# Another prologue for a clustered attention and two feed-forward layers: one-hot rows of head 0 without DMA, a growing lookahead, heads 2 and 3 prepared in the loop

### Which function is being tuned?

```python
q_assign = argmax(einsum('bhsd,hcd->bhsc', q_n, c_n), axis=-1)   # 16 clusters per head
k_assign = argmax(einsum('bhsd,hcd->bhsc', k_n, c_n), axis=-1)
mask = q_assign[:, :, :, None] == k_assign[:, :, None, :]
scores = where(mask, scale * q @ k.T, -1e9)
attn = softmax(scores)
x = (attn @ v)                       # as (1536, 512)
g = P(h) / (Q(h) + 1e-6), h = x @ w_in;  x = g @ w_out     # first layer
g = h - tanh(h),          h = x @ w_in;  out = g @ w_out   # second layer
```

### Which lines change?

The diff, by parts:

- The centroids' load is issued by ACT. POOL makes only the high half of head 0's q, DVE its low half (low_first). The centroid arithmetic on DVE is shorter and comes after the two low halves.
- TensorE starts with WARM = 8 matmuls of the identity with itself, whose result is overwritten.
- ACT copies all four banks of head 0, then the centroid table in one copy.
- Head 0's one-hot rows are written by DVE beside 64 zero columns into a buffer of the probabilities (hot0_nat), transposed by TensorE in twelve transposes of 80 columns, so that they arrive on rows 64 to 79 of PSUM, and copied from there into qk_b, the queries' by ACT, the keys' times -2^100 by DVE. The six DMAs of head 0 fall away.
- Head 1's one-hot rows go the usual way through POOL, with HOT(1) in step 1. SIM(1) is done in two halves around head 0's transposes.
- Only tiles 0 and 1 are scored ahead of the loop; steps 4 and 5 score two tiles each, so that from step 6 on four tiles are ahead as before. The exponentials follow (EXPS_AT).
- (2,K1), SIM(2) and HOT(2), and all units of head 3, are placed by hand in steps 0 to 7; (4,Q0) stays in step 7, now after values.
- SP: v of head 1 moves to step 0, the coefficients to step 1, the four weight chunks to steps 7, 19, 31 and 43. In each step `early_at` comes ahead of values, `late_at` behind it.

```diff
+    WARM = 8
         FIRST_UNITS = [(0, Q0, "s0a"), (0, Q1, "s0b"), (0, K0, "s1a"), (0, K1, "s1b"), (0, SIM, "pv"),
-                       (1, Q0, "pt0"), (1, Q1, "pt1"), (1, K0, "pr"), (1, K1, "s0b"), (0, HOT, "s0a"),
-                       (1, SIM, "pv"), (2, Q0, "pt0"), (2, Q1, "pt1"), (2, K0, "pr"), (2, K1, "s1b")]
+                       (1, Q0, "pt0"), (1, Q1, "pt1"), (1, K0, "pr"), (1, K1, "s0a"), (1, SIM, "pv"),
+                       (2, Q0, "pr"), (2, Q1, "pv"), (2, K0, "pr"), (2, K1, "pv"), (2, SIM, "pv")]
...
+        for k, units in {0: [(2, K1)], 3: [(3, Q0)], 4: [(3, Q1)], 5: [(2, HOT), (3, K0)], 6: [(3, K1)],
+                         7: [(3, SIM)]}.items():
+            early_at[k] = units
+        late_at[1], late_at[7] = [(2, SIM), (1, HOT)], [(4, Q0)]
...
+        SCORES_AT = {0: [2], 1: [3], 2: [4], 3: [5], 4: [6, 7], 5: [8, 9]}
+        SCORES_AT |= {k: [k + LOOK] for k in range(T, TILES - LOOK)}
+        EXPS_AT = {0: [1], 1: [2], 2: [3], 3: [4], 4: [5, 6], 5: [7, 8]}
+        EXPS_AT |= {k: [k + LOOK - 1] for k in range(T, TILES - LOOK + 1)}
...
+        hot0_sim, hot0 = (s_ps[0][:, 1, at:at + 2 * T * C].rearrange("p (t c) -> p t c", c=C) for at in (0, 2 * T * C))
+        hot0_nat = [probs[i][:, :].rearrange("p (t x) -> p t x", x=P) for i in (1, 2)]
...
 @@ SyncE @@
-            spread_hot(0)
-            for c in range(PRELOAD):
-                load_weights(c)
+                if k % 12 == 7 and k // 12 < PRELOAD:
+                    load_weights(k // 12)
...
 @@ POOL @@
-            split_q(0)
+            for i in range(2):
+                pool.memset(hot0_nat[i][:, :, 0:D], 0.0).then_inc(hot0_zero, 1)
+            pool.wait_ge(q_in[0], 16)
+            hi_of(nq[:, :, 0:D].bitcast(F32R), raw_q[0][:, :].rearrange("p (t d) -> p t d", t=T)).then_inc(q_hi_first, 1)
             split_q(1)
             split_k(1)
-            split_v(0)
             split_q(2)
             split_k(2)
+            rank_hot(1)
+            split_v(0)
...
 @@ ACT @@
+            act.dma_start(cent[:, :], cent_rows).then_inc(small_in, 16)
...
+            for half in range(2):
+                act.wait_ge(hot0_t, half + 1)
+                act.activation(qk_b[0][D:D + C, 0, half * HALF:(half + 1) * HALF], s_ps[1][D:D + C, half, 0:HALF],
+                               ACT.Copy).then_inc(hot0_q, 1)
+            copy_unit(2, Q0)
             exp_tile(0)
-            exp_tile(1)
-            copy_unit(1, HOT)
-            exp_tile(2)
+            copy_unit(2, Q1)
+            copy_unit(2, K0)
...
 @@ DVE @@
+            def head_0_hot():
+                dve.wait_ge(prep_done, prepared(0, SIM))
+                link(dve.tensor_reduce(hot0_sim, pv_ps[:, 0:HALF].rearrange("p (t j c) -> p t c j", j=2, c=C),
+                                       AX.X, ALU.add))
+                dve.sem_inc(sim_read, 1)
+                dve.wait_ge(rank_ready, C)
+                rank_first(hot0_sim, hot0)
+                dve.tensor_tensor(hot0_nat[0][:, :, D:D + C], hot0[:, 0:T, :], best_of(0),
+                                  ALU.is_equal).then_inc(hot0_ready, 1)
+                dve.tensor_tensor(hot0_nat[1][:, :, D:D + C], hot0[:, T:2 * T, :], best_of(1),
+                                  ALU.not_equal).then_inc(hot0_ready, 1)
+            def head_0_keys():
+                dve.wait_ge(dup_in[0], 48)
+                for half in range(2):
+                    dve.wait_ge(hot0_t, 2 + half + 1)
+                    dve.tensor_scalar(qk_b[0][D:D + C, 1, half * HALF:(half + 1) * HALF],
+                                      pt_ps[half][D:D + C, 0:HALF], -BIG, None, ALU.mult).then_inc(hot0_k, 1)
+            head_0_hot()
+            head_0_keys()
+            read_sim(1)
+            read_top(1)
             row_max(0)
             row_max(1)
-            row_max(2)
-            row_max(3)
-            read_sim(2)
...
 @@ TensorE @@
+            def head_0_hot():
+                pe.wait_ge(hot0_zero, 2)
+                for i, bank in enumerate(("s1a", "s1b", "pt0", "pt1")):
+                    a, half = divmod(i, 2)
+                    if half == 0:
+                        pe.wait_ge(hot0_ready, a + 1)
+                    wait_copied(pe, *((0, K0), (0, K1), (1, Q0), (1, Q1))[i])
+                    for t in range(HT):
+                        last = pe.transpose(BANK[bank][0:D + C, t * P:(t + 1) * P],
+                                            hot0_nat[a][:, half * HT + t, 0:D + C], ident[:, :])
+                    last.then_inc(hot0_t, 1)
             pe.wait_ge(ident_ready, 2)
+            for i in range(WARM):
+                pe.matmul(pt_ps[1][:, 0:P], ident[:, :], ident[:, :], start=True, stop=True)
+            for u in (Q0, Q1, K0, K1):
+                unit(0, u)
...
+            pe.wait_ge(cent_copied, 1)
+            unit(0, SIM)
+            for u in (Q0, Q1, K0, K1):
+                unit(1, u)
+            unit(1, SIM, (0,))
+            head_0_hot()
+            unit(1, SIM, (1,))
+            unit(2, Q0)
             score_tile(0)
             score_tile(1)
-            score_tile(2)
-            unit(1, HOT)
-            score_tile(3)
-            unit(2, SIM)
+            unit(2, Q1)
+            unit(2, K0)
```

More of the change, by code:

```diff
@@ L619, in round_weights @@
                 act.activation(w_hi[c % NF][:, :], w_raw[c % NF][:, :], ACT.Copy).then_inc(w_hi_done, 1)
+            for u in (Q0, Q1, K0, K1):
+                copy_unit(0, u)
             act.wait_ge(cent_t, 1)
[L623 to L628, removed]
+            act.activation(cq[:, :, :, :], pr_ps[:, 0:2 * P].rearrange("p (j h c) -> p h j c", j=2, h=H),
+                           ACT.Copy).then_inc(cent_copied, 1)
+            for u in (Q0, Q1, K0, K1):
+                copy_unit(1, u)
+            for half in range(2):
[3 more added lines that the diff above has]
+            copy_unit(2, Q0)
             exp_tile(0)
-            exp_tile(1)
-            copy_unit(1, HOT)
-            exp_tile(2)
+            copy_unit(2, Q1)
+            copy_unit(2, K0)
             def g_high(n):
@@ L685, in _ @@
                 pt_high(k, 1)
-                for g, u in units_at[k]:
+                for g, u in early_at[k]:
                     if u == HOT:
                         copy_unit(g, u)
[L689 to L692, removed]
+                for m in EXPS_AT.get(k, ()):
+                    exp_tile(m)
+                for g, u in early_at[k]:
+                    if u != HOT and u != SIM:
+                        copy_unit(g, u)
+                for g, u in late_at[k]:
+                    if u != SIM:
                         copy_unit(g, u)
@@ L765, in _ @@
[L765 to L771, removed]
@@ L788, in read_top2 @@
             def read_top2(g):
-                dve.wait_ge(hot_ranked, g - FIRST + 1)
+                dve.wait_ge(hot_ranked, g)
                 dve.reduce_max(top2[:, :], hot[:, :, :], AX.X).then_inc(top2_done, 1)
[L793 to L814, removed]
+            def rank_first(sim_of, hot_of):
+                link(dve.reduce_max(top[:, :], sim_of, AX.X))
+                link(dve.tensor_tensor(hot_of, sim_of, top[:, :].unsqueeze(2).broadcast_to([P, 2 * T, C]), ALU.is_equal))
+                link(dve.tensor_tensor(hot_of, hot_of, rank[:, :].unsqueeze(1).broadcast_to([P, 2 * T, C]), ALU.mult))
+                link(dve.reduce_max(top2[:, :], hot_of, AX.X))
@@ L913, in _ @@
                     read_top2((k + 9) // T)
-                if k + LOOK < TILES:
-                    row_max(k + LOOK)
+                for m in SCORES_AT.get(k, ()):
+                    row_max(m)
                 if k % 12 == 9:
                     row_inverse(k // 12)
-                if r == 5 and 2 <= (k + 13) // T < HEADS:
+                if r == 5 and 4 <= (k + 13) // T < HEADS:
                     read_sim((k + 13) // T)
+                if k in (1, 7):
+                    read_sim(2 + k // T)
                 if k == 8:
@@ L1047, in _ @@
             pe.wait_ge(ident_ready, 2)
-            for g, u in first[:2]:
-                unit(g, u)
-            pe.wait_ge(cent_ready, 2)
+            for i in range(WARM):
+                pe.matmul(pt_ps[1][:, 0:P], ident[:, :], ident[:, :], start=True, stop=True)
+            for u in (Q0, Q1, K0, K1):
+                unit(0, u)
+            pe.wait_ge(cent_ready, 1)
             for part in range(2):
@@ L1116, in _ @@
                 transpose_probs(k)
-                if k + LOOK < TILES:
-                    score_tile(k + LOOK)
-                for g, u in units_at[k]:
-                    if u != SIM:
-                        unit(g, u)
+                later = SCORES_AT.get(k, ())
+                for m in later[:1]:
+                    score_tile(m)
+                for g, u in early_at[k]:
+                    unit(g, u)
                 if k >= HT:
                     values(k)
-                for g, u in units_at[k]:
-                    if u == SIM:
-                        unit(g, u)
```

(4 more changed lines are left out.)

150 lines of the change are left out of this document (78 added, 72 removed).

### What did one profiled run look like?

One profiled execution on the slowest core, in us unless ns is written; L12 is line 12 of the kernel. 1 busy time (PEld: TensorE's weight loads), 2 busy tenths in 40 slices (PEclk: granted clock), 3 DMA queues, 4 the chain that ended last, 5 costly groups with the idle time before them and its releaser, 6 DMA issues.

```text
span 811.9 us, 11531 instructions
## 1 busy us (share of the span) xinstructions
PE 789.7 (97%) x4074; PEld 680.6 (84%) x4074; DVE 506.6 (62%) x786; ACT 503.2 (62%) x962; POOL 307.6 (38%) x339
## 2 busy tenths in 40 slices
PE   6899999999999999999999999999999999999998
PEld 5899999999998777887888888888888888888886
DVE  4588888888888689999887788986211211121111
ACT  3588898898899778878666677776322322232222
POOL 5345675675666252222222221226522222212221
PEclk9999999999999999999999999999999999999999
DMA  4634333334321152100000021116000100000001
GB/s 130 179 84 106 86 94 101 91 94 103 95 69 35 36 166 78 52 1 0 1 1 0 1 67 64 32 51 204 1 1 1 52 1 1 1 25 28 1 0 53
DMA packets 40553, 44.36 MB, mean 55 GB/s; under 512 B 5072, under 2 KB 30768, under 8 KB 40496
## 3 DMA queue, kind: packets, MB, share of 16 engines
q1 hardware_dynamic: 40496, 43.62, 19.1%
HBM read 29.40 MB, written 3.19 MB: 40 GB/s over the span
## 4 chain that ended last, share of the span: by engine, by line
PE 79%; DVE 12%; ACT 3%; DMA 2%; SPq 1%; issue 1%; POOL 1%; POOLq 0%; DVEq 0%; ACTq 0%
PE y_ps L1108 27%; PE h_ps L1085 26%; PE pv_ps L1042 7%; PE s_ps L1012 7%; PE pt_ps L1025 7%; PE pr_ps L968 2%; PE pr_ps L991 2%; DVE f_a L895 2%; DVE w_lo L856 2%; DVE f_t L901 2%; DVE f_bc L899 2%; DVE f_bc L882 2%; SPq L332 1%; DMA qk_b<-hot_t 1%; DVE f_t L887 1%
## 5 line engine op out<-in xcount | busy, mean ns | idle before, releaser
L535 POOL TENSOR_TENSOR g_lo<-f_t,g_hi 128x512 fp32r<-128x512 f32 x96 | 125.1, 1304 | 369.3 <-ACT g_hi L638 369.3
L936 DVE TENSOR_TENSOR f_t<-h_ps,f_a 128x512 f32<-128x512 f32 x48 | 33.2, 692 | 203.4 <-ACT f_a L713 203.4
L1085 PE MATMUL h_ps<-x_hi,w_hi 128*128 128x512 f32 x384 | 149.5, 389 | 1.3 <-DVE w_lo L856 1.3
L1085 PE MATMUL h_ps<-x_lo,w_hi 128*128 128x512 f32 x384 | 149.5, 389 | 0.0
L1085 PE MATMUL h_ps<-x_hi,w_lo 128*128 128x512 f32 x384 | 149.4, 389 | 0.0
L638 ACT ACTIVATE g_hi<-f_t 128x512 fp32r<-128x512 f32 x96 | 60.8, 633 | 139.7 <-PE y_ps L1108 123.4
L831 DVE TENSOR_TENSOR pt_lo<-pt_ps,pt_hi 128x384 fp32r<-128x384 f32 x192 | 98.8, 550 | 19.8 <-ACT pt_hi L601 18.2
L601 ACT ACTIVATE pt_hi<-pt_ps 128x384 fp32r<-128x384 f32 x192 | 84.9, 491 | 26.9 <-PE pt_ps L1025 26.0
L818 DVE TENSOR_REDUCE nmax<-s_ps 128x1 f32<-128x768 f32 x96 | 91.1, 949 | 6.3 <-PE s_ps L1012 6.2
L594 ACT ACTIVATE probs<-s_ps,nmax 128x768 f32<-128x768 f32 x96 | 86.8, 904 | 3.4 <-DVE nmax L818 3.4
L1085 PEld LDWEIGHTS h_ps<-x_hi,w_hi 128*128 128x128 f32 x384 | 72.1, 188 | 16.6 <-DVE w_lo L856 1.8
(11 more groups left out here) (128 smaller groups left out, 1524.9 us busy)
## 6 DMA issues: line engine op xcount, KB each, us to landing
w_raw<-in_moe_w_in_dram SPq DMA_DIRECT2D x32, 256.0 KB, 2.8
w_raw<-in_moe_w_out_dram SPq DMA_DIRECT2D x32, 256.0 KB, 3.4
ka<-qk_b SPq DMA_DIRECT2D x32, 192.0 KB, 3.1
raw_q<-in_q_dram SPq DMA_DIRECT2D x16, 192.0 KB, 2.6
raw_k<-in_k_dram SPq DMA_DIRECT2D x16, 192.0 KB, 3.0
raw_v<-in_v_dram SPq DMA_DIRECT2D x16, 192.0 KB, 3.2
qk_b<-qa SPq DMA_DIRECT2D x16, 192.0 KB, 2.7
rz<-z_rows SPq DMA_DIRECT2D x16, 192.0 KB, 3.4
```

The costliest lines, as they stand in the source:

```text
L535: pool.tensor_tensor(g_lo[n % 2][:, :], f_t[n % 2][:, :], g_hi[n % 2][:, :].bitcast(F32), ALU.subtract).then_inc(g_lo_done, 1)
L936: dve.tensor_tensor(f_t[n % 2][:, :], h_ps[n % 4][:, :], f_a[n % 2][:, :], ALU.subtract).then_inc(g_done, 1)
L1085: last = pe.matmul(h_ps[n % 4][:, :], w[f][:, ws], x[:, cols], start=(kt == 0 and i == 0), stop=(kt == KT - 1 and i == 2))
```

### How long did it take before?

| | us |
|---|---|
| median of 3 runs | 813.06 (812.52, 813.06, 815.91) |
| the profiled execution, its own time | 813.71 |
| its span, first to last instruction | 811.9 |
| PE busy | 789.7 (97%), 4074 matmuls |
| DVE busy | 506.6 (62%) |
| ACT busy | 503.2 (62%) |
| POOL busy | 307.6 (38%) |

### What was predicted before the run?

Before tile 6, dependent single operations and TensorE's low clock bound the start, 24.7 of 49.16 us. Tile 6 at 35.8 with 1.6 owed gains 11.7, taking 813.71 to 802.0; range 799.5 to 810.5, alone 799.5 to 805.5.

### What happened to the run time?

Run time went down by 1.3%.

| | before | changed |
|---|---|---|
| median, us | 813.77 (4 runs: 812.52 to 815.91) | 803.20 (4 runs: 799.89 to 804.98) |
| ratio, 95% interval | | 0.9868 [0.9849, 0.9888] |
| the profiled execution, own time | 813.71 | 804.98 |
| its span | 811.9 | 803.2 |

A second series on another occasion gave the same code 801.18 (4 runs: 800.56 to 801.29) against 814.65, ratio 0.9835 [0.9820, 0.9849]. So the change is worth 10.6 to 13.5 us, and 802.0 was forecast. Part of that spread is a thing that the profile names, part is the kernel before, whose 30 executions in the three later series lie between 812.17 and 816.01.

What follows compares the result with a forecast made beforehand.

Steps and rivals of the forecast that it cites:

- The mark at tile 6: Start of tile 6's transposes, 49.16 us before; forecast gain there 11.7 us with 1.6 us of work still owed.
- The start: Up to SIM(0): q ready at 4.4 us, eight matmuls at 0.41 us each end at 4.8, DVE starts at 9.8.
- the bound of 1.3 us: At the eight opening matmuls: a lower matmul price could make the forecast time up to 1.3 us shorter.
- First tiles: Scores of tiles 0 and 1 to 15.8 us, then row maximum 0.97 and exp 1.1, giving a loop start of 17.4.
- S_0: Start on TensorE of the TILES loop's pass 0, tile 0's transposes: forecast 17.4 us, before 31.91.
- S_6: Start on TensorE of loop pass 6, tile 6's transposes: forecast 35.8 us, before 49.16.
- rival A: Clock rises, then falls back among early transposes and SIM units: gain 2.8 to 5 us, time 809.5 (808.5 to 811); chance 0.17.
- The steps: Loop passes 0 to 5: starts at 17.4, 20.2, 23.1, 27.9 (pass 4), 35.8 (pass 6), including 0.6 row wait and 0.9 ACT overrun.
- The queue on SP: Before tile 6: four weight chunks stood ahead of head 1's rows, 4.65 us of issue, TensorE idle 0.94; moved to later steps.
- the forecast alone: Whole kernel without rivals: 802.0 us, 799.5 to 805.5, allowing up to 3 us for stalls of heads 2 and 3; chance 0.62.
- B: At the start: the eight matmuls raise no clock; time 812 us (811 to 815.5); chance 0.12.
- C: At the start: the eight matmuls, 1.0 us each, end at 9.5 and delay everything 4.7 us: 816.7; chance 0.06.

Runs made afterwards that it cites:

- the clock part: Kernel before with identity matmuls added to keep the clock up: eight in front alone 811.35 us; with fifteen fillers behind them 812.22 us.
- fillers: Extra identity matmuls meant to hold the clock; seven added to the changed kernel: 801.15 us, measured again 802.27 us.

### Why was the prediction right, point by point?

*Where the time is.* The mark at tile 6 carried: 8.75 us there and 8.73 in the end for the first profiled execution, 11.55 and 12.51 for the second, which lacks a wait of 0.83 behind the mark.

*The start.* The eight matmuls took 3.78 us, 0.47 each, where I took the 0.41 of a 384-column matmul; they stand as sixteen in the records. The Trainium skill's four passes ("FP8 and Floating Point Precision", TensorE Precision Notes) made it, by my estimate, up to 8 us at the low level; the row shows half. q was ready at 4.86, not 4.4, as DVE first runs two centroid operations whose input came late. So the eight end 0.4 us behind q, as forecast. In the second series' execution the centroids came later still and q was ready at 5.46, 0.2 behind the eight: there the two centroid operations ahead of q's low half on DVE are what the start waits for. And the bound of 1.3 us that I gave for a cheaper matmul was too wide, as q would have held all but 0.4 of it. DVE began SIM(0) at 9.87 (9.8), both one-hot writes were done at 12.60 (12.55).

*First tiles.* Here the forecast's condition decided. It let the clock stay up and gave S_0 = 17.4 and S_6 = 35.8. The second series, where it did, has 18.10 and 36.01: S_0 is 0.7 late, the scores starting at 15.09 and not 14.4, and the steps behind it are 0.5 short, so that S_6 fits in part by luck. The first profiled execution has 20.93 and 38.81: the clock fell as in rival A, at 10.2 us, among head 1's transposes, but rose again at 20.5, behind the scores of tiles 0 and 1. I had A wait for step 1, at 27.9 or later, and priced it at 7.5 us; it is 2.8. That is the mis-sized term: no execution of the changed kernel came near A's 808.5 to 811.

*The steps.* From S_0 to S_6 I had 18.4 us; measured 17.88 and 17.91 in the two. S_1 came 2.40 behind S_0 (2.8: ACT made head 2's copies while TensorE still transposed tile 0), S_2 2.94 (2.9), S_4 4.80 (4.8), S_5 3.73 (3.7, of which 0.6 a wait for head 1's rows; measured 0.41), S_6 4.01 (4.2). The last was right for a wrong reason: I charged 0.9 for ACT's exponentials, but TensorE waited 0.47 for ACT's copy of hot_t out of the bank that (3,K0) shares.

*The queue on SP.* Right in sign, too small. I priced the weights' old place by the 0.94 us wait in the earlier trace rows; alone it measured 3.7 us in the kernel before (some 2 without the clock's share), and putting it back into the changed one costs 6.5 (ratios 0.9948 and 0.9868; the marks differ by 6.3). The 4.65 us that I called the chunks' issue are those of head 1's own rows; the chunks are issued from 26.24 to 31.60, 5.4 us.

*The rivals.* A's fall of the clock happened, by the clock readings, in three of eight executions and, with its price corrected, is most of the scatter of the kernel. The three times, 802.83 to 804.98, lie inside the 799.5 to 805.5 of the forecast alone, which was that wide for stalls of heads 2 and 3 and not for a fall of the clock: that they fit is luck. The stalls it allowed 3 us for don't show up to the mark. B (the matmuls raise nothing) is out: 1.29 us for the six transposes at 5.29, SIM(0) in 1.51. C's price is out: the eight ended at 5.29, not 9.5.
The Trainium skill ("TensorE: Matmul & The Clock Gate", Part 4: PE-mode transpose) says that transposes don't engage the full clock, as they don't count as busy the same way. The fall at 10.2 among transposes and SIM units agrees; the second series, 1.00 over the same instructions, doesn't. Nor does the kernel before with the chunks late, whose first SIM unit took 1.50 us with only transposes ahead of it. As a rule it holds only sometimes here.

*Still open:* what decides in one execution whether the clock falls. The instructions were the same, and TensorE stood idle less between 5.29 and 9.80 us in the execution that lost the clock (0.69 us) than in the one that kept it (0.91), so more idle time there is not the cause. And what brought the rise at 20.5: only the order of events is shown. Nor was every part of the change undone by itself: the low halves on DVE, ACT's copies of all four banks and the places of heads 2 and 3 in the loop are measured only with the rest.

### What carries over to other kernels?

Measure a prologue at a mark behind it, where the kernel reaches its steady bound, and count the work still owed there. Treat raising the clock and removing waits as one edit: in the kernel before, the clock part brought 2.3 or 3.8 us, late chunks 3.7, and both together 9.2. A one-time bulk load in a queue ahead of small urgent DMAs can cost far more than the last wait in the chain shows (here 0.94 us of wait, 3.7 and 6.5 us of time), and after any change compare several executions by their granted clock before you believe two microseconds.

### What of the hardware was not expected

- A granted clock of 1.00 in the records doesn't mean the full level at the start of a trace. In the kernel without the eight matmuls it reads 1.00 over the stretch in which twelve transposes take 2.81 us and eight score matmuls 2.56:

```profile
5.00:24.60 19.60, 19.08 (x87) 18.36 (x88) 7.83 (x19) 8.02 (x18) 10.22 (x15) 1.00 0.44 115
```

  So 1.000 is the best state of the changed kernel, but says nothing in the kernel before; there the prices in the chain have to be read.
- Identical code, run by run, may keep or lose the full clock in the same 10 us, worth 2.8 us of 803 at the mark. And the clock rose early in one execution of the kernel before with late chunks, on transposes alone, where another of the kernel before stayed at the lower level past 30 us.
- Plain float32 matmuls of 128 columns cost 0.47 us each at the lower level (3.78 us for eight). At the full one four fillers, eight in the records, took 0.99 us in the chain, 0.25 each.
